# Strided attention, channel mixing and a Fourier layer on one core: batch 0 in its own step order, W1 and Fourier loads further ahead

### What is the reference?

```python
# attention, 8 heads of 64: heads 0-3 local, heads 4-7 strided
mask_local   = (rel >= 0) & (rel < 32)
mask_strided = (rel >= 0) & (pos[None, :] % 32 == pos[:, None] % 32)
x = softmax(where(mask, q @ k.T / 8, -1e9)) @ v
# layer 0
u = x + (x.T @ U @ V).T                       # U 576x32, V 32x576
x = u + relu(u @ w_ch1) @ w_ch2               # 512 -> 2048 -> 512
# layer 1
u  = x + real(fft(fft(x, axis=1), axis=2))
un = (u - mean(u)) / sqrt(var(u) + 1e-6)
out = u + relu(un @ w_ch1) @ w_ch2
```

### Which lines change?

Batch 0's attention gets its own order, `first_attention`, in 15 steps on all engines: each stage of a token block lies in a step of its own, scores alternate between two pairs of banks, and turned probabilities, weighted sums, turned results and projections have a bank each. Rings of q, k, v, of the results and of their parts are one deeper, GpSimd makes both parts of the attention result (ScalarE made the high one), and the first W1 and W2 chunks are loaded and split later in the opening. In the slots W1 is split three chunks ahead where it was two, and loaded four ahead where it was three. `x2_tok` in DRAM has a row more per batch, since each batch's last token is stored a second time, ahead of its second half, so that `x2` comes in two loads of 96 partitions where there were four (96, 95, 1 and 96 partitions); stores into it are cut at the batch halves. The token constants have 112 rows where there were 97. Fourier loads are issued three slots ahead of the transform, `x2` before the constants, and the constants are split in the two slots before the transform. The transforms of batches 0, 1 and 3 start two or four slots later (`D_START`). Sums of a tile are taken bank by bank.

```diff
-QRING = 4
-XRING = 3
+QRING = 5
+XRING = 4
+HRING = 3
 KINDS = 5
 PAD = 64
 A_SLOTS = 14
-D_START = (3 * FT, 4 * FT, 6 * FT + 2, 7 * FT + 2)
+A_STEPS = NQ + 4
+D_START = (3 * FT + 2, 4 * FT + 4, 6 * FT + 2, 7 * FT + 4)
 D_SLOTS = 15
+D_LEAD = 3
+S_ROWS = 112
+X2_ROWS = SEQ + 1
+TURN_BANK, O_BANK, XT_BANK, G_BANK = (4, 7), (5, 7), (6, 5), (7, 6)
...
+def pieces_of_rows(tile, j):
+
+    out, at, end = [], TILE * tile + P * j, TILE * tile + P * j + P
+    while at < end:
+        b, s0 = at // SEQ, at % SEQ
+        half = s0 // HALF
+        size = min(SEQ * b + HALF * (half + 1), end) - at
+        out.append((X2_ROWS * b + s0 + half, at - (TILE * tile + P * j), size))
+        if s0 + size == SEQ:
+            out.append((X2_ROWS * b + HALF, at - (TILE * tile + P * j) + size - 1, 1))
+        at += size
+    return out
+
+
+def sum_stores(tiles):
+
+    if tiles <= TILES:
+        return 16 * sum(len(pieces_of_rows(t, j)) for t in range(tiles) for j in range(SUBS))
+    return sum_stores(TILES) + 16 * SUBS * (tiles - TILES)
...
+def score_bank(a):
+
+    return 5 if a >= NQ else 2 * (a % 2)
+
+
+def spread_bank(b, i):
+
+    return 5 + i % 2 if b else i % 4
...
-        probs_t = att.take("probs_t", [P, HG * P], f32)
+        probs_t = att.take("probs_t", [P, 2, HG * P], f32)
         xn = att.take("xn", [P, XRING, HG * DH], f32)
-        xh = att.take("xh", [P, 2, HG * DH], f32r)
-        xl = att.take("xl", [P, 2, HG * DH], f32r)
+        xh = att.take("xh", [P, HRING, HG * DH], f32r)
+        xl = att.take("xl", [P, HRING, HG * DH], f32r)
...
-                    sp.dma_start((x2_tok, out)[m][r0:r0 + P, :], xr[:, j, :]).then_inc(s_sumst, 16)
-
-            def load_dft_constants():
+                    if m:
+                        sp.dma_start(out[r0:r0 + P, :], xr[:, j, :]).then_inc(s_sumst, 16)
+                        continue
+                    for row, at, size in pieces_of_rows(t, j):
+                        sp.dma_start(x2_tok[row:row + size, :], xr[at:at + size, j, :]).then_inc(s_sumst, 16)
+
+            def attention_done():
+
                 sp.wait_ge(s_u, 2 * CT * BATCH)
                 sp.wait_ge(s_gacc, NQ * BATCH)
                 sp.wait_ge(s_mix, 2 * BATCH)
                 for i in range(XRING):
                     sp.wait_ge(s_xst[i], token_stores(NQ * BATCH, i))
-                sp.dma_start(dcs_raw[0:TT + 1].rearrange("p t c -> p (t c)"), dft_s).then_inc(s_sraw, 16)
+
+            def load_dft_constants():
+                sp.dma_start(dcs_raw[0:S_ROWS].rearrange("p t c -> p (t c)"), dft_s).then_inc(s_sraw, 16)
                 sp.dma_start(dcc_raw[:].rearrange("p t c -> p (t c)"), dft_c).then_inc(s_craw, 16)
 
             def load_x2(b):
 
-                sp.wait_ge(s_sumst, 16 * SUBS * ((SEQ * (b + 1) - 1) // TILE + 1))
+                sp.wait_ge(s_sumst, sum_stores((SEQ * (b + 1) - 1) // TILE + 1))
                 if b:
                     sp.wait_ge(s_tun, 2 * GROUPS * b)
-                r0 = SEQ * b
-                for t in range(1):
-                    sp.dma_start(x2[0:TT, 0:GROUPS, :],
+                for side in range(2):
+                    r0 = X2_ROWS * b + HALF * side
+                    sp.dma_start(x2[0:TT, GROUPS * side:GROUPS * side + GROUPS, :],
                                  x2_tok[r0:r0 + HALF, :].rearrange("(t p) c -> p t c", p=TT)).then_inc(s_x2in[b], 16)
-                sp.dma_start(x2[1:TT, GROUPS, :], x2_tok[r0 + HALF:r0 + HALF + TT - 1, :]).then_inc(s_x2in[b], 16)
-                sp.dma_start(x2[0:1, GROUPS, :], x2_tok[r0 + SEQ - 1:r0 + SEQ, :]).then_inc(s_x2in[b], 16)
-                sp.dma_start(x2[0:TT, GROUPS + 1:2 * GROUPS, :],
-                             x2_tok[r0 + HALF + TT - 1:r0 + SEQ - 1, :].rearrange("(t p) c -> p t c", p=TT)
-                             ).then_inc(s_x2in[b], 16)
 
             def store_u2(b):
                 sp.wait_ge(s_ua, GROUPS * (b + 1))
@@ -331,53 +370,53 @@
             load_qkv(1)
             sp.dma_start(u_raw[:], u_rows).then_inc(s_uraw, 16)
             load_qkv(2)
-            load_qkv(3)
             for g in range(4):
                 sp.dma_start(v_raw[RANK * g:RANK * g + RANK, PAD:PAD + SEQ], v_mix).then_inc(s_vraw, 16)
-            for i in range(3):
-                load_w1(i)
-            for i in range(4):
-                load_w2(i)
-            load_w1(3)
-            for t in range(A_SLOTS):
-                if 4 <= t + 2 < NQ:
+            load_qkv(3)
+            load_qkv(4)
+            for t in range(A_STEPS):
...
+            for t in range(A_STEPS):
+                if t >= 3 and t + 2 < NQ + 3:
                     load_qkv(t + 2)
-                if 0 <= t - 2 < NQ:
-                    store_tokens(t - 2)
-                if t >= A_SLOTS - 2:
-                    load_qkv(NQ + t - A_SLOTS + 2)
+                if 0 <= t - 3 < NQ:
+                    store_tokens(t - 3)
+                if 5 <= t < 9:
+                    load_w1(t - 5)
+                if 6 <= t < 10:
+                    load_w2(t - 6)
             load_residual(0)
 
             for g in range(2 * SLOTS):
                 tile, f = g // FT, g % FT
-                if g + 3 >= RING1 and g + 3 < 2 * SLOTS:
-                    load_w1(g + 3)
+                if g + 4 < 2 * SLOTS:
+                    load_w1(g + 4)
                 if g + 4 < FT:
                     load_w2(g + 4)
                 at = attention_at(g)
                 if at:
                     b, t = at
-                    if t + 2 < NQ:
-                        load_qkv(NQ * b + t + 2)
+                    if t + 3 < NQ:
+                        load_qkv(NQ * b + t + 3)
                     if 0 <= t - 2 < NQ:
                         store_tokens(NQ * b + t - 2)
-                if f >= FT - 2 and g < (BATCH - 2) * FT:
-                    load_qkv(NQ * (g // FT + 2) + f - FT + 2)
+                if f >= FT - 3 and g < (BATCH - 2) * FT:
+                    load_qkv(NQ * (g // FT + 2) + f - FT + 3)
                 if SLOTS - FT + 1 <= g < SLOTS + 1:
                     load_w2(FT + g - 1 - SLOTS + FT)
                 if f == 1 and tile:
                     store_sums(tile - 1)
                 if f == 4 and tile:
                     load_residual(tile)
-                if g == D_START[0] - 1:
-                    load_dft_constants()
+                if g == D_START[0] - D_LEAD:
+                    attention_done()
                 for b in range(BATCH):
-                    if g == D_START[b] - 1:
+                    if g == D_START[b] - D_LEAD:
                         load_x2(b)
                     if g == D_START[b] + 10:
                         store_u2(b)
+                if g == D_START[0] - D_LEAD:
+                    load_dft_constants()
...
-            def token_low(a):
+            def token_parts(a):
 
                 r = rows_of(a % NQ)
+                x, hi = xn[0:r, a % XRING, :], xh[0:r, a % HRING, :]
+                pool.wait_ge(s_xn, a + 1)
+                if a >= HRING:
+                    pool.wait_ge(s_g, a - HRING + 1)
+                    pool.wait_ge(s_xl, a - HRING + 1)
+                nc.gpsimd.tensor_copy(hi, x).then_inc(s_xh, 1)
                 pool.wait_ge(s_xh, a + 1)
-                if a >= 2:
-                    pool.wait_ge(s_g, a - 1)
-                nc.gpsimd.tensor_tensor(xl[0:r, a % 2, :], xn[0:r, a % XRING, :], xh[0:r, a % 2, :].bitcast(f32),
-                                        ALU.subtract).then_inc(s_xl, 1)
+                nc.gpsimd.tensor_tensor(xl[0:r, a % HRING, :], x, hi.bitcast(f32), ALU.subtract).then_inc(s_xl, 1)
...
-                if t in (6, 9):
-                    weight1_high((t - 6) // 3)
-                if t in (8, 10):
-                    weight2_high((t - 8) // 2)
+                if t in (10, 12, 13):
+                    weight1_high((10, 12, 13).index(t))
+                if t in (11, 13):
+                    weight2_high((t - 11) // 2)
...
-                if g + 2 < 2 * SLOTS:
-                    weight1_high(g + 2)
+                if g + 3 < 2 * SLOTS:
+                    weight1_high(g + 3)
...
+                if g == D_START[0] - 2:
+                    token_constants()
+                if g == D_START[0] - 1:
+                    channel_constants()
...
+            def first_attention(t):
+                if t < NQ:
+                    mask_scores(t)
+                if 0 <= t - 1 < NQ:
+                    row_sums(t - 1)
+                    inverses(t - 1)
+                if 0 <= t - 2 < NQ:
+                    norm(t - 2)
+                if 0 <= t - 4 < NQ:
+                    gather_mix(t - 4)
+                if t == A_STEPS - 2:
+                    for i in range(4):
+                        add_u(0, i)
+                if t == A_STEPS - 1:
+                    for i in range(4, 8):
+                        add_u(0, i)
...
-                dve.wait_ge(s_used, FT * (tile + 1))
                 dve.wait_ge(s_xr, 16 * tile + 16)
```

(171 more changed lines are left out.)

14 lines of the change are left out of this document (7 added, 7 removed).

### What does the profiler show before the change?

How to read it: one execution, slowest core, us unless ns; L and a number is a source line. 1 busy time by engine, 2 the same in 40 slices (tenths; PEclk the granted TensorE clock), 3 DMA queues, 4 the chain that set the end, 5 groups by cost and what they waited for, 6 DMA issues and landing times.

```text
span 1110.7 us, 15526 instructions
## 1 busy us (share of the span) xinstructions
PE 1018.7 (92%) x5584; PEld 895.2 (81%) x5584; DVE 462.3 (42%) x1254; ACT 397.2 (36%) x1040; POOL 124.2 (11%) x130
## 2 busy tenths in 40 slices
PE   6778999999989963999999998998999999999998
PEld 5667787778877853987988887987988888888887
DVE  3443345344544424364363244364364242332432
ACT  4435563455345412243233342232233222222221
POOL 0111221011011002012010234012010000000000
PEclk9999999999999985999999998999999999999999
DMA  6234434332342233134232435134133122231321
GB/s 216 78 96 126 143 100 145 110 110 62 127 138 88 70 92 104 47 97 119 70 100 95 161 125 154 45 94 147 48 94 120 58 95 89 64 123 57 109 80 41
DMA packets 59653, 112.17 MB, mean 101 GB/s; under 512 B 6105, under 2 KB 10969, under 8 KB 59578
## 3 DMA queue, kind: packets, MB, share of 16 engines
q1 hardware_dynamic: 59578, 111.19, 31.9%
HBM read 92.29 MB, written 18.87 MB: 100 GB/s over the span
## 4 chain that ended last, share of the span: by engine, by line
PE 68%; DVE 10%; ACT 9%; issue 5%; DMA 4%; SPq 2%; POOL 2%; DVEq 0%; ACTq 0%; POOLq 0%
PE bank L1080 12%; PE bank L1082 11%; PE bank L1081 11%; PE bank L1104 8%; PE bank L1103 8%; PE bank L1102 8%; ACT probs L463 4%; DVE w1l L774 3%; DMA x<-x_tok 3%; DVE probs L672 2%; PE bank L1128 2%; ACT hh L546 2%; ACT w1h L518 2%; PE bank L1007 2%; DMA u_tok<-x 1%
## 5 line engine op out<-in xcount | busy, mean ns | idle before, releaser
L1080 PE MATMUL bank<-uh,w1h 128*128 128x384 f32 x768 | 268.4, 350 | 60.6 <-DVE w1l L774 57.1
L791 DVE SCALAR_TENSOR_TENSOR hl<-bank,hh 128x384 fp32r<-128x384 f32 x192 | 106.8, 556 | 448.5 <-ACT hh L546 448.5
L1082 PE MATMUL bank<-uh,w1l 128*128 128x384 f32 x768 | 261.5, 340 | 0.0
L1081 PE MATMUL bank<-ul,w1h 128*128 128x384 f32 x768 | 261.3, 340 | 0.0
L546 ACT ACTIVATE hh<-bank 128x384 fp32r<-128x384 f32 x192 | 94.3, 491 | 443.8 <-PE bank L1082 443.8
L1102 PE MATMUL bank<-w2h,hh 128*128 128x512 f32 x576 | 229.8, 399 | 0.0
L1104 PE MATMUL bank<-w2h,hl 128*128 128x512 f32 x576 | 228.1, 396 | 0.0
L1103 PE MATMUL bank<-w2l,hh 128*128 128x512 f32 x576 | 227.0, 394 | 0.0
L1080 PEld LDWEIGHTS bank<-uh,w1h 128*128 128x128 f32 x768 | 146.5, 191 | 88.0 <-DVE w1l L774 83.3
L774 DVE TENSOR_TENSOR w1l<-w_raw,w1h 128x512 fp32r<-128x512 f32 x192 | 137.4, 716 | 71.7 <-ACT w1h L518 71.7
L1081 PEld LDWEIGHTS bank<-ul,w1h 128*128 128x128 f32 x768 | 147.0, 191 | 0.5
(11 more groups left out here) (97 smaller groups left out, 841.8 us busy)
## 6 DMA issues: line engine op xcount, KB each, us to landing
w_raw<-w SPq DMA_DIRECT2D x224, 256.0 KB, 2.7
qkv_sb<-qkv SPq DMA_DIRECT2D x44, 382.0 KB, 3.0
xr<-x_tok SPq DMA_DIRECT2D x6, 768.0 KB, 4.9
x_tok<-xr SPq DMA_DIRECT2D x18, 256.0 KB, 4.0
u_tok<-x SPq DMA_DIRECT2D x8, 576.0 KB, 5.4
xr<-u_tok SPq DMA_DIRECT2D x6, 768.0 KB, 4.7
result<-xr SPq DMA_DIRECT2D x18, 256.0 KB, 3.2
x_tok<-xn SPq DMA_DIRECT2D x24, 96.0 KB
```

The source lines that it names most:

```text
L791: nc.vector.scalar_tensor_tensor(hl[:, h % 2, :], bank[3 + h % 2][:, 0:TILE], 0.0, hh[:, h % 2, :].bitcast(f32), ALU.max, ALU.subtract).th ...
L1080: mm(dst, w1h[:, h % RING1, c, :], uh[:, c, :], start=(c == 0), stop=False)
L1081: mm(dst, w1h[:, h % RING1, c, :], ul[:, c, :], start=False, stop=False)
L1082: ins = mm(dst, w1l[:, h % RING1, c, :], uh[:, c, :], start=False, stop=(c == CT - 1))
```

### How fast was the old version?

| what | value |
|---|---|
| time, median of 3 (range) | 1111.62 us (1110.09 to 1112.68) |
| the profiled execution's own time | 1112.45 us |
| its span in the profile | 1110.7 us |
| TensorE busy | 1018.7 us (92%) |
| VectorE, ScalarE, GpSimd busy | 462.3, 397.2, 124.2 us |
| first load of q, k, v landed, TensorE starts | 4.8 us |
| first W1 product of the first slot starts | 77.6 us |
| granted TensorE clock, 410 to 430 and 430 to 440 us | 0.50, 0.51 (1.00 from 440) |
| one 128x384 product at 434.6 us and at 82.0 us | 0.32, 0.17 us |

### Faster or slower?

Change in run time: -7.6%.

The changed kernel takes 1027.83 us (median of four, 1023.95 to 1028.07) against 1110.86 us: a ratio of 0.9242 (95% interval 0.9227 to 0.9257), 83.0 us less. The forecast was 1052 us, 1039 to 1069. The profiled execution is the fastest of the four (1023.95 us, span 1022.1 us), so its spans add up to 88.6 us rather than 83.

The account below looks back on a forecast made before the run. TensorE was taken to bound the kernel almost everywhere except three places. Opening minus 9, W1 parts minus 25, Fourier start minus 24 and 3 more, added costs plus 1 sum to minus 60: 1052 us, from 1039 to 1069.

Parts of the forecast that it names:

- The three places: Where TensorE does not bound the kernel: batch 0's opening (minus 9), W1 parts (minus 25), Fourier start (minus 24 and 3).
- TensorE's 54 us of work: Opening: TensorE's work in 77.6 us, to run nearly back to back after a 4.8 us load, with about 10 us fill and tail.
- Fourier start: Stop of 27.0 us on the late x2 load: loads issued three slots ahead should have landed; minus 24, 3 more for slow clock.
- W1 lead: After 80 us: a third chunk of lead exceeds any of the short waits for w1l; minus 25 us, a few staying.
- the long stop: The 27.0 us in one piece of TensorE's 57.1 us waiting for w1l, hung on the load of x2.
- 35 short waits: The other 30 us behind w1l, in slots where in-order ScalarE and VectorE queues carry attention or transform work.
- Opening: Batch 0's attention: a bank per stage and one stage per step shorten it to 69 us; minus 9.
- Added costs: A few single-row stores, a copy on GpSimd and moved constant splits, all off TensorE; plus 1 us.
- The other side: Early sync-queue waits and row-by-row stores hold W1 loads back, stalling TensorE longer: 1118 us; chance of slower 0.03.

### Why was the prediction right in its direction and wrong in its size?

The forecast was 1052 us, between 1039 and 1069; the kernel takes 1027.8 us, 83 us less than before where 60 were expected. The three places and their causes were right; two of the three terms were mis-sized. The step that failed most is that the waits for W1's low parts were priced at their idle time (25 us, measured 38); the second is that TensorE's 54 us of work in the opening were taken as a floor (9 us, measured 15).

**Main cause.** Three costs were removed, each shown by putting one part back in the changed kernel: with W1 split two chunks ahead again it takes 38 us longer (1065.93 us), with the old transfer shapes 24 us (1051.6 us), with batch 0's old step order 15 us (1042.92 us). That is 77 of the 83 us. The remaining 6 us were not taken apart. An estimate for most of them: TensorE's stop at the Fourier start was 27.0 us before and 21.7 with the old shapes in the changed kernel, 5.3 less. Putting the Fourier loads back to one slot ahead costs 14 us (1041.57 us, one run), but shares its stop with the transfer shapes, so the two don't add up. The later transform starts, the order of x2 and constants and the sums taken bank by bank were put back in no run.

**W1 lead, expected 25 us, measured 38.** The prediction took the 30 us that TensorE idles behind w1l, apart from the long stop, for the whole price, and called them 35 short waits. They are 30 short ones in tiles 0 to 2 (19.7 us) and five in the Fourier stages, of which three are long (2.5, 4.0 and 3.4 us). The short ones cost more than their idle time: the product after a wait does not overlap with the one ahead of it. In a dense row a 128x384 product lasts 0.33 us and the next starts 0.17 us after it; behind each of the 30 waits the first lasts 0.44 us. The chain of waits of the kernel before shows one such start and the two products behind it (start, us, what):

```profile
88.69 0.44 PE bank L1080
89.13 0.17 PE bank L1081
89.31 0.17 PE bank L1082
```

0.44 instead of 0.17 us is 0.27 us more a wait, which the busy column hides as work; 30 waits make 8.1 us, and by that much TensorE's busy time in tiles 0 to 2 fell (294.75 to 286.62 us with the same 1835 products), beside 19.7 us of idle. With W1 split two chunks ahead again, these tiles took 29.3 us more and the rest of the kernel 10.4 us more.

In the Fourier stages the three long waits stand beside falls of the granted clock to half, for 3.4, 6.8 and 3.4 us; both are gone in the changed kernel. Not all of it is W1's: with W1 two chunks ahead again only the 4.0 us wait came back behind w1l, with its 6.8 us at half clock (and 3.4 us at half clock behind a 1.8 us wait for `ul`, the low part of the activations). In the kernel before, the chain puts the other two long waits behind a load of x2 that took 7.6 and 7.3 us to land, so they belong to the Fourier loads.

**Opening, expected 9 us, measured 15 (19 in the profiled execution).** The sum took TensorE's 54 us of work as given and only packed it. It was work at the lower rate: the weighted-sum products, 64 columns wide, at a median of 0.369 us, and the 128x384 products from 78.3 us on 0.32 us each in the chain, where they take 0.17 us from 82 us on. That is TensorE's 1.2 GHz level of 1.2 and 2.4 GHz. The granted clock read 1.00 there only because the profile's first clock record comes at 81.4 us, where it rises; the column shows 1.00 where it has no record, and the durations had to be read instead. What shows that the pauses were the cause: the kernel before, with 168 spare products put into the pauses and nothing removed, was 18 us faster (1093.1 us, one run), its weighted-sum products at 0.248 us. The changed kernel reaches the full rate only from 35.8 to 52.8 us and falls back while its tail waits from engine to engine (busy 2.74 of 8 us from 52 to 60 us, granted clock 0.55). With the new order and no full rate at all, the opening took 63.5 us in one run against 77.4 to 77.6 with the old one, 14 us. In three more profiled runs with the new order it took 62.0 us with 3.4 us at the full rate, and 58.7 and 58.2 us with 17 us of it, so the full rate is worth up to 5 us more. Whether the clock also makes the 4 us between the profiled execution and the others of the changed kernel is open: the others were not traced, and their mean granted clocks, 0.995, 1.000 and 0.995 against 0.995, don't settle it. The Trainium skill, "TensorE: Matmul & The Clock Gate", Part 1, states that TensorE starts at 1.2 GHz and gets 2.4 GHz once it has been kept busy; the trace agrees with the two levels and the start. It also shows what TensorE did without getting the higher one: in the kernel before it was busy 16.2 of the 20 us from 40 to 60 us, and stayed at the lower level through all of the first 81 us.

**Fourier start, expected 27 us, measured 31.6 over slots 48 to 63.** Right in size, but the reason was left open between lead, order and shape. The shape carries most: with old shapes and the three-slot lead TensorE still stopped for 21.7 us, and these slots took 23.7 of the 31.6 us more; with new shapes and a one-slot lead it stopped for 11.1 us. The load of x2, on which the prediction hung the stop, is only the last of what came late. In the kernel before the chain shows the constants (L302 of 97 partitions, L303 of 128), and x2 (L312 of 96, L314 of 95, L315 of 1) one behind another in the sync queue:

```profile
390.04 0.25 SPq L302
390.35 6.97 SPq L303
397.37 2.00 SPq L312
399.41 5.94 SPq L314
405.39 6.28 SPq L315
```

The four issues behind the 97-row transfer took 2 to 7 us where the x2 and constant loads take 0.35 to 0.51 in the changed kernel, and ScalarE also waited 19.4 us for the constants. With the old shapes put back in the changed kernel an issue behind the 97 rows took up to 10.3 us; but there x2 stood ahead of them, and the stop hung on the landing of the constants. The Trainium skill, "DMA: Bandwidth & Descriptors", section "Why a DMA increments its semaphore by 16 and not by 1", says that a copy issued from the sync engine runs on the largest number of DMA engines, 16 at most, that divides the outermost size (other than 1) of both its sides; that makes 16 for 96, 112 or 128 rows, 5 for 95 and 1 for 97. The trace agrees: from 394 to 397 us of the kernel before, with the 97 rows on their way, the 16 DMA engines are busy 6% of their time, as much as one of them makes, and move 25 GB/s; and with 112 rows the constants landed in 10.6 us (758.6 KB) where the 97 rows put back in the changed kernel took 32.4 us (657 KB).

**Added costs, expected 1 us.** None is visible. The extra single-row stores and GpSimd's second operation (143.7 us busy against 124.2) lie off TensorE's path.

**The other side** was that early sync-queue waits would hold W1 loads back. No wait of TensorE for w1l is left after the opening, so it did not happen.

### What carries over to other kernels?

Price a wait on the busiest engine as its idle time plus the slower start behind it (here 0.27 us each) plus what the clock loses; the dense row of short waits here cost half as much again as its idle sum. Where TensorE is busy but pausing, compare one product's duration with the same shape in a dense stretch before taking its busy time as the floor. Give a transfer a partition count that is a multiple of 16, even by padding or storing a row twice, before giving it more lead.

### What did the runs show of the hardware that was not expected?

- More work made the kernel faster: 168 spare 128x128 products in the pauses of the old opening brought the first W1 product from 77.6 to 62.0 us (one run).
- TensorE stayed at its lower level through 81 us in which it was busy about 70% of the time; and a granted clock of 1.00 ahead of the profile's first clock record says nothing (0.32 us for a product that takes 0.17 us later, in the same column of 1.00).
- One 97-row transfer of 657 KB slowed what was issued behind it: the 645 KB of channel constants, 128 rows, took 31.6 us to land behind it in the kernel before and 11.5 us behind the 112-row one. It also held the queue that issues: one W1 load behind it took 10.3 us to issue, with x2 already out of the way.
